# The first two slots of expert 0 are closed after five of six token blocks, and its weights are brought in during the sixth

**Trace summary.** One profiled execution on the slowest core, in us unless ns is written; L12 is line 12 of the kernel. 1 busy time (PEld: TensorE's weight loads), 2 busy tenths in 40 slices (PEclk: granted clock), 3 DMA queues, 4 the chain that ended last, 5 costly groups with the idle time before them and its releaser, 6 DMA issues.

```text
span 1045.0 us, 20899 instructions
## 1 busy us (share of the span) xinstructions
PE 991.8 (95%) x6545; PEld 865.1 (83%) x6546; DVE 513.8 (49%) x1137; ACT 347.7 (33%) x651; POOL 456.4 (44%) x378
## 2 busy tenths in 40 slices
PE   4999999999999999999999999995699999999994
PEld 3888888888899899898898998995588888888883
DVE  4888888888846435335354354344122222322221
ACT  3777777777711211211211111111122222222220
POOL 4866977778302002113012021005585756647640
PEclk9999999999999999999999999998799999999998
DMA  7676467673453320300200200007898887887600
GB/s 246 225 244 205 160 219 234 238 232 97 110 180 85 111 61 1 86 7 30 61 0 30 60 0 30 1 1 286 267 393 268 256 277 249 252 268 245 233 32 20
DMA packets 62700, 156.73 MB, mean 150 GB/s; under 512 B 11070, under 2 KB 23486, under 8 KB 58432
## 3 DMA queue, kind: packets, MB, share of 16 engines
q1 hardware_dynamic: 42640, 79.30, 24.7%
q0 software_dynamic: 16992, 71.33, 19.1%
q10 hardware_dynamic: 3024, 5.53, 1.8%
HBM read 139.78 MB, written 17.66 MB: 151 GB/s over the span
## 4 chain that ended last, share of the span: by engine, by line
PE 89%; DMA 2%; issue 1%; DVE 1%; POOL 1%; ACT 0%; SPq 0%; DVEq 0%; POOLq 0%; ACTq 0%
PE psum L763 20%; PE psum L771 18%; PE psum L917 12%; PE psum L897 12%; PE psum L675 8%; PE psum L707 8%; PE psum L689 7%; PE psum L907 2%; PE psum L832 1%; PE psum L886 1%; DMA routed<-pad_rows 1%; PE psum L824 1%; DMA w_sb<-w_experts 1%; DMA routed<-rows,slot 0%; POOL w_sb L594 0%
## 5 line engine op out<-in xcount | busy, mean ns | idle before, releaser
L594 POOL TENSOR_TENSOR w_sb<-w_raw,w_sb 128x1024 f32 (+1 forms) x64 | 151.0, 2383 | 89.7 <-DMA w_sb<-w_experts 88.8
L1201 DVE TENSOR_TENSOR g<-psum,tanh 128x384 f32<-128x384 f32 x96 | 53.5, 557 | 210.8 <-ACT tanh L1006 210.7
L1006 ACT ACTIVATE tanh<-psum 128x384 f32<-128x384 f32 x96 | 47.2, 492 | 281.0 <-PE psum L763 281.0
L763 PE MATMUL psum<-x_hi,win_hi 128*128 128x384 f32 x384 | 132.5, 345 | 0.0
L763 PE MATMUL psum<-x_hi,win_lo 128*128 128x384 f32 x384 | 129.4, 337 | 0.0
L763 PE MATMUL psum<-x_lo,win_hi 128*128 128x384 f32 x384 | 129.1, 336 | 0.0
L897 PE MATMUL psum<-w_sb,xt_hi 128*128 x368 | 119.8, 407 | 1.8 <-DVE xt_lo L1348 1.8
L948 ACT ACTIVATE prob<-psum,negmax 128x576 f32<-128x576 f32 x144 | 101.1, 740 | 56.5 <-DVE negmax L1113 56.5
L1130 DVE SCALAR_TENSOR_TENSOR prob<-psum,thr,prob 128x576 f32<-128x576 f32 x144 | 112.0, 816 | 13.1 <-DVE thr L1121 6.0
L675 PE MATMUL psum<-klo,qst 128*128 128x288 f32 x320 | 102.0, 338 | 17.1 <-DVE qst L1165 12.8
L917 PE MATMUL psum<-w_sb,ht_hi 128*128 x368 | 115.7, 396 | 1.7 <-DVE ht_lo L1354 1.7
(11 more groups left out here) (153 smaller groups left out, 1723.3 us busy)
## 6 DMA issues: line engine op xcount, KB each, us to landing
w_raw<-w_experts SPq DMA_DIRECT2D x64, 512.0 KB, 4.9
w_sb<-w_experts POOLq DMA_DIRECT2D x32, 1024.0 KB, 9.1
raw<-qk SPq DMA_DIRECT2D x16, 640.0 KB, 4.5
khi<-qk POOLq DMA_DIRECT2D x16, 640.0 KB, 7.1
qst<-qk POOLq DMA_DIRECT2D x16, 576.0 KB, 9.3
xr<-routed ACTq DMA_DIRECT2D x21, 257.0 KB, 5.6
raw<-q_packed SPq DMA_DIRECT2D x16, 288.0 KB, 6.2
x_t<-xpair SPq DMA_DIRECT2D x16, 288.0 KB, 2.2
```

Of the source, the lines that this page charges most:

```text
L594: pool.tensor_tensor(w_sb[:, columns(o + EW, CH)], raw_part[:, n * CH:n * CH + CH], w_sb[:, columns(o, CH)], ALU.subtract).then_inc(wlo_re ...
L763: last = pe.matmul(hps[f % 2], w[:, o:o + P], x[:, c, :], start=c == 0 and n == 0, stop=c == DC - 1 and n == 2)
```

**Starting point.**

- median of 3 runs: 1049.21 us (1047.6 to 1049.79)
- profiled execution: its own time: 1046.58 us
- profiled execution: span: 1045.0 us
- TensorE busy in the span: 991.8 us (95%)
- mean granted clock: 0.984 of full
- last logits product of the sixth block ends: 720.87 us
- table complete (VectorE): 729.5 us
- first slot's rows land, second slot's rows land: about 735.6 us, 748.48 us
- TensorE busy without a gap from: 750.8 us

**Computes.**

```python
# q, k, v: (4, 8, 576, 64); scores below max - 0.02 are left out of the softmax
attn_out = _attn_ref(q, k, v, tau)
x = attn_out.transpose(0, 2, 1, 3).reshape(2304, 512)
h = x @ w_in                        # 512 x 2048
x = (h - np.tanh(h)) @ w_out        # 2048 x 512
logits = x @ w_gate                 # 8 experts
e_idx = np.argmax(logits, axis=1)
gate_w = softmax(logits)[arange, e_idx]
eom = sigmoid(x @ w_output_gate)
for e in range(8):                  # top-1 experts, 512 x 1024 and 1024 x 512
    mask = e_idx == e
    ye = np.maximum(x[mask] @ w1[e], 0.0) @ w2[e]
    out[mask] = gate_w[mask, None] * eom[mask, e, None] * ye
```

**Change tried.** Slots 0 and 1 always hold the first 256 rows of expert 0. When the ranks of the fifth block are known, its count is known too; 256 pad rows are stored from there on, and if the count is below 256, the rows of the sixth block begin at row 256 (`shift`), which the counts for the table take in. The rows of the two slots are read once five blocks are scattered. The first dense weights are kept in order of their output chunk and the weight buffer of the experts is laid over them in another order, so that expert 0's first weights are loaded and split from the middle of the sixth block on. On TensorE the ranks and the total of the sixth block now come behind the hidden product of slot 0; the table is awaited ahead of slot 2. Slots are now at most 27 in place of 25.

```diff
-    SLOTS = TOKENS // P + E - 1
+    EARLY = 2
+    SLOTS = TOKENS // P + E - 1 + EARLY
...
+        x_hi, x_lo = [sbw("x_hi0", [P, DC, TB], f32r)], [sbw("x_lo0", [P, DC, TB], f32r)]
...
-            load_raw(0, 0)
+                    sp.dma_start(into[:, o:o + CH], w_experts[e][:, part * EH + o:part * EH + o + CH]).then_inc(wraw_loaded[part][n], 16)
+
+            load_raw(0, 0, w1_raw, None)
 
             for k in range(2, BLOCKS):
                 sp.wait_ge(h_ready, FC * (k - 1) + 3)
                 load_x(sp, k)
 
-
-            sp.wait_ge(glo_ready, BLOCKS * FC)
-            load_raw(0, 1)
-            sp.wait_ge(pads_known, 1)
+            load_raw(0, 1, w1_raw, 0)
+
+            sp.wait_ge(early_known, EARLY)
+            for n in range(EARLY):
+                r = sp.value_load(table[0:1, T_EARLY + n:T_EARLY + n + 1], min_val=0, max_val=E * REGION - P)
+                sp.dma_start(routed[bass.ds(r, P), :], pad_rows[:, :]).then_inc(early_stored, 16)
+            sp.wait_ge(early_stored, 16 * EARLY)
+            sp.wait_ge(scattered, 16 * BT * (BLOCKS - 1))
+            sp.dma_start(xr[0][:, :], routed[0:P, :]).then_inc(xr_loaded[0], 16)
+            sp.wait_ge(h_ready, BLOCKS * FC)
+            sp.dma_start(xr[1][:, :], routed[P:2 * P, :]).then_inc(xr_loaded[1], 16)
+            for n in range(PIECES):
+                sp.wait_ge(wlo_ready[1], n + 1)
+                sp.dma_start(w1_raw[:, n * CH:n * CH + CH], w_experts[1][:, n * CH:n * CH + CH]).then_inc(wraw_loaded[0][n], 16)
 
             def pad(e):
                 r = sp.value_load(table[0:1, T_PAD + e:T_PAD + e + 1], min_val=0, max_val=E * REGION - P)
-                sp.dma_start(routed[bass.ds(r, P), :], pad_rows[:, :]).then_inc(pads_stored[min(e, 1)], 16)
-
-            FIRST_PADS = 3
-            pad(0)
-            for e in range(1, E):
+                sp.dma_start(routed[bass.ds(r, P), :], pad_rows[:, :]).then_inc(pads_stored[min(e // FIRST_PADS, 1)], 16)
+
+            sp.wait_ge(pads_known, 1)
+            for e in range(FIRST_PADS + 1):
                 pad(e)
-                if e == FIRST_PADS:
-
-                    sp.wait_ge(pads_stored[0], 16)
-                    sp.wait_ge(scattered, 16 * BT * BLOCKS)
-                    sp.dma_start(xr[0][:, :], routed[0:P, :]).then_inc(xr_loaded[0], 16)
+            sp.wait_ge(pads_stored[0], 16 * FIRST_PADS)
+            sp.wait_ge(scattered, 16 * BT * BLOCKS)
             sp.wait_ge(table_ready, 2)
-            sp.wait_ge(pads_stored[1], 16 * (E - 1))
-            load_rows(sp, 1, 1)
-            with sp.Fori(1, E) as e:
-                load_raw(e, 0)
-                load_raw(e, 1)
+            sp.wait_ge(meta_ready, 1)
+            sp.wait_ge(xt_done, 1)
+            load_rows(sp, 2, 0)
+            for e in range(FIRST_PADS + 1, E):
+                pad(e)
+            sp.wait_ge(pads_stored[1], 16 * (E - FIRST_PADS))
+            sp.wait_ge(meta_ready, 2)
+            sp.wait_ge(xt_done, 2)
+            load_rows(sp, 3, 1)
+            load_raw(1, 1, w2_raw, None)
+            with sp.Fori(2, E) as e:
+                load_raw(e, 0, w1_raw, 0)
+                load_raw(e, 1, w2_raw, 1)
...
-            scatter_rows(BLOCKS - 2)
-
 
             def load_hi(e, s, part, pieces=(0, 1)):
 
                 for n in pieces:
                     o = part * EH + n * (EH // 2)
-                    pool.dma_start(w_sb[:, columns(2 * s * EW + o, EH // 2)], w_experts[e][:, o:o + EH // 2]).then_inc(whi_loaded[part][n], 16)
+                    pool.dma_start(w_sb[:, columns(s * EH + 2 * part * EW + n * (EH // 2), EH // 2)], w_experts[e][:, o:o + EH // 2]).then_inc(whi_loaded[part][n], 16)
 
             def split_lo(e, s, part, pieces=range(PIECES)):
 
-                raw_part = (w1_raw, w2_raw)[part]
+                raw_part = w1_raw if part == 0 or isinstance(e, int) and e == 0 else w2_raw
                 for n in pieces:
                     if n % (PIECES // 2) == 0:
                         pool.wait_ge(whi_loaded[part][n // (PIECES // 2)], 16 * e + 16)
                     pool.wait_ge(wraw_loaded[part][n], 16 * e + 16)
-                    o = 2 * s * EW + (part * EH + n * CH)
+                    o = s * EH + (2 * part * EW + n * CH)
                     pool.tensor_tensor(w_sb[:, columns(o + EW, CH)], raw_part[:, n * CH:n * CH + CH],
                                        w_sb[:, columns(o, CH)], ALU.subtract).then_inc(wlo_ready[part], 1)
 
+            last_block = FC * (BLOCKS - 1)
+
+            def in_pause(f, part, n):
+
+                pool.wait_ge(glo_ready, last_block + f + 1)
+                split_lo(0, 0, part, (n,))
+
+            pool.wait_ge(h_ready, last_block + FC // 2)
+            load_hi(0, 0, 0)
+            in_pause(FC // 2, 0, 0)
+            in_pause(FC // 2 + 1, 0, 1)
+            pool.wait_ge(y_ready, last_block + FC // 2)
+            load_hi(0, 0, 1)
+            in_pause(FC // 2 + 2, 0, 2)
+            in_pause(FC // 2 + 3, 0, 3)
+            in_pause(FC - 4, 1, 0)
+            scatter_rows(BLOCKS - 2)
+            in_pause(FC - 2, 1, 1)
+            in_pause(FC - 1, 1, 2)
+            in_pause(FC - 1, 1, 3)
             pool.wait_ge(h_ready, BLOCKS * FC)
-            load_hi(0, 0, 0)
-            load_hi(0, 0, 1, (0,))
-            split_lo(0, 0, 0, (0, 1))
+            load_hi(1, 1, 0)
+            pool.wait_ge(early_stored, 16 * EARLY)
             scatter_rows(BLOCKS - 1)
             pool.wait_ge(table_ready, 2)
-            split_lo(0, 0, 0, (2, 3))
-            pool.wait_ge(xr_loaded[0], 16)
-            load_hi(0, 0, 1, (1,))
-            split_lo(0, 0, 1)
+            split_lo(1, 1, 0, (0, 1))
+            pool.wait_ge(xr_loaded[0], 32)
             pool.wait_ge(y_ready, BLOCKS * FC)
-            pool.wait_ge(xr_loaded[1], 16)
-            load_hi(1, 1, 0)
             load_hi(1, 1, 1)
-            split_lo(1, 1, 0)
+            split_lo(1, 1, 0, (2, 3))
             split_lo(1, 1, 1)
...
-                    o = c * FF + f * P
+                    o = (f * DC + c) * P
...
+                if early:
+                    last = pe.matmul(rps[:, BT * E:BT * E + E], ones[:, :], counts[:, BT, :], start=True, stop=True)
                 last.then_inc(ranks_done, 1)
...
-                            ranks(k - 1)
+                            ranks(k - 1, closing)
...
-            ranks(BLOCKS - 1)
-
-            pe.wait_ge(lg_read, BLOCKS)
-            pe.matmul(lps[:, 0:E], ones[:, :], counts[:, BT, :], start=True, stop=True).then_inc(total_done, 1)
-
-
-            pe.wait_ge(table_ready, 2)
-            pe.wait_ge(slot_ready, BLOCKS)
 
             def expert(i, part):
 
-                at = lambda section: table[0:1, bass.ds(section + i, 1)]
+                if isinstance(i, int) and i < EARLY:
+                    pe.wait_ge(wlo_ready[part], PIECES)
+                    return 0
...
             transpose_x(0, 0)
             expert_hidden(0)
+            ranks(BLOCKS - 1)
+            pe.wait_ge(lg_read, BLOCKS)
+            pe.matmul(lps[:, 0:E], ones[:, :], counts[:, BT, :], start=True, stop=True).then_inc(total_done, 1)
             transpose_x(1, 1)
             transpose_h(0)
-            with pe.Fori(0, (SLOTS - 1) // 2) as j:
+            expert_hidden(1)
+            expert_down(0)
+            transpose_h(1)
+            pe.wait_ge(table_ready, 2)
+            pe.wait_ge(slot_ready, BLOCKS)
+            transpose_x(2, 0)
+            expert_down(1)
+            used = pe.value_load(table[0:1, T_USED:T_USED + 1], min_val=E, max_val=SLOTS)
+            expert_hidden(2)
+            transpose_x(3, 1)
+            transpose_h(2)
+            with pe.Fori(0, (SLOTS - 3) // 2) as j:
                 for s in (1, 0):
-                    i = 2 * j + 2 - s
+                    i = 2 * j + 4 - s
...
-            gate_exponentials(BLOCKS - 1)
...
+            x_hi_part(0)
+            gate_exponentials(BLOCKS - 1)
+            relus(0)
+            x_hi_part(1)
+            h_hi_part(0)
+            relus(1)
+            h_hi_part(1)
+            x_hi_part(2)
...
+            next_rows(4, 0)
+            relus(2)
+            x_hi_part(3)
+            next_rows(5, 1)
+            h_hi_part(2)
...
+                if isinstance(k, int) and k == BLOCKS - 1:
+                    dve.wait_ge(shift_ready, 1)
+                if early:
+                    before_it = rps[0:1, BT * E:BT * E + 1]
+                    dve.tensor_scalar(short[:, :], rps[:, BT * E:BT * E + 1], -1.0, float(EARLY * P), ALU.mult, ALU.add).then_inc(short_ready, 1)
+                    for m in range(EARLY):
+                        dve.tensor_scalar(table[0:1, T_EARLY + m:T_EARLY + m + 1], before_it, float(m * P), None, ALU.add).then_inc(early_known, 1)
...
+                    dve.wait_ge(short_ready, 1)
+                    dve.tensor_scalar(shift[:, 0:1], short[:, :], 0.0, None, ALU.max).then_inc(short_ready, 1)
+                    dve.wait_ge(short_ready, 2)
```

(121 more changed lines are left out.)

60 lines of the change are left out of this document (19 added, 41 removed).

**Predicted.** TensorE was taken to bound the expert stage, with idle time just ahead of it; 18 us won at the transition, less 2 us for slot 3's rows and 1 us for the clock, gave 1034 us, 8 in 10 between 1028 and 1041.

**Outcome.** About level: a run takes 0.48% less time than it did.

The kernel after takes 1043.29 us (median of 8 runs, 1040.93 to 1044.50), the kernel before, run beside it, 1047.57 us (8 runs). The ratio is 0.9952, with a 95% interval of 0.9936 to 0.9969: faster, but by 0.5% where 1.5% was forecast.

What follows compares the result with a forecast made beforehand.

Steps and rivals of the forecast that it cites:

- TensorE's idle time sets the transition: From 720 to 750 us TensorE was said to be idle for 18.5 us, mostly ended by the gathered rows.
- two slots of ready rows fill it: During routing, scatter and pads, TensorE was to get two hidden products and a down product, 16.7 us of work.
- The sum for the transition: Dense blocks to experts: down 1 ends at 751.5 us, against 769.8 for the same work before; 18 us before deductions.
- 2 for the fourth slot's rows: Deduction at the transition: 2 us because slot 3's rows wait for the later pads.
- 1 for the clock: Deduction at the transition: 1 us for a TensorE clock that may dip in the shorter pauses.
- a lead at 770 us is a lead at the end: Expert stage: the 18 us won at the transition, less 2 and 1 us, was carried to the kernel's end.
- busy all the time: Expert stage: TensorE bounds it, busy without pause from 750 us on, with products of 5.60 and 5.50 us.
- no slot is added: Expert 0 fills three slots before and still does with its first 256 rows padded, so no slot is added.
- The fear that padding costs expert 0 a further slot: Expert 0: padding adds a 12.4 us slot, late ranks eat the rest, about 1052 us; slower by over 0.2%: 0.03.
- the splits in the sixth block: Last dense block: GpSimd's splits were to run beside VectorE work that has slack; no size given.

**Why the forecast was too good.**

**The outcome's main cause.** The transition from the dense blocks to the experts became 13.9 us shorter (the fourth slot's hidden product starts at 762.76 us in place of 776.70), but two things behind it took 11.0 us back, and the span fell by 3.0 us only. First, GpSimd's stream of split weights for experts 2 to 7 had nothing in reserve at one point before, and it did not move as far as TensorE: 7 us at its two ends, 11.2 us where TensorE ran into it. That wait, the half clock behind it and a late output scatter cost 6.6 us. Second, the table and GpSimd's loop grew by two slots that nobody uses, and GpSimd walks through them behind the last output: 4.4 us. With the wait for raw weights and the further loop iteration both taken away (and expert 1's low part of its second weights left out) the kernel took 1033.51 us, a ratio of 0.9876 to the kernel before, against 0.9952 for the change as it is.

**That TensorE's idle time sets the transition, and that two slots of ready rows fill it: right.** The forecast had TensorE idle for 18.5 us between 720 and 750 us and mostly waiting for gathered rows. It is now busy there for 25.5 us in place of 11.5, and its wait for gathered rows fell from 14.6 us to 0.7.

**The sum for the transition, 18 us less 2 for the fourth slot's rows and 1 for the clock: nearly right.** It was 13.9 us and not 15. The second slot's down product ended at 753.9 us, 16.0 us ahead of the kernel before where the forecast had 751.5 and 18; the fourth slot's rows then cost 2.1 us. The part most off was the clock. Slot 0's hidden product started at 723.00 us, as forecast, but took 8.21 us and not 5.60; the clock granted from 722 to 728 us was 0.50, the lower of its two levels (1.2 GHz). So the last ranks came at 731.2 us and not at about 729, and rows and pads with them.

**That a lead at 770 us is a lead at the end: wrong, and this is the step that failed.** The forecast took "busy all the time" from the profile before as a property of the expert stage. It was true only at that timing. The other stream is GpSimd's, one half expert after another: ask for the rounded half, wait 4 to 8 us, split for 9.45 us, write an output tile. Twelve requests lie between 779.91 and 985.00 us in the kernel before, and between 772.97 and 978.06 in the kernel after, 205.1 us for eleven cycles in both, 18.6 us each, or 37.3 us an expert. TensorE's own work is 20 slots of 12.4 us for seven experts, 35.4 us each. So the stream that feeds it was not the faster one; TensorE was not held up because it started late enough, and at the first half of expert 6 nothing was in reserve (split at 949.61 us, used at 949.95). Nothing in the change made a cycle shorter, and the first request could come only 6.9 us earlier, since GpSimd stood 11.9 us for expert 1's raw second weights, asked for behind the pads and the fourth slot's rows. Somewhat shorter waits for landings gave 4.3 us more up to expert 6 (split at 938.46 us), and TensorE, there 13.5 us earlier than before, waited 2.15 us. It ran that product at half clock for over 3 us (7.25 us, the next one 5.68). At 971 us it waited 1.44 us for a VectorE subtraction that stood behind an output whose buffer a scatter still held; the scatter had been asked for behind the weight requests. Its lead over the kernel before is 13.5 us at the 17th slot's hidden product, 11.2 at the 18th (the first of expert 6), 9.6 at the 19th, 7.9 at the 21st and 7.3 at the end.

With the raw weights asked for ahead of the wait for the pads, and GpSimd's loop one iteration shorter, TensorE began the fourth slot at 763.39 us, nearly as early, did not wait at expert 6, whose first half was split 2.4 us earlier, and from the fourth slot on lost 1.1 us in place of 6.6 (1034.53 us, ratio 0.9886). That shows the cause. The earlier request alone brought 2 us (1040.40 us), which is not clear of noise: in its trace the late waits were gone, but the fourth slot's product started 2.2 us later and ran at the lower clock (7.80 us). Making the low part without the raw weights brought TensorE's time from the fourth slot on from 261.4 to 256.2 us (254.8 before).

**That no slot is added: right for the work, wrong for the loop.** 23 slots are computed before and after. But the loops are written for the largest number, which went from 25 to 27. On GpSimd that is one more iteration, and it stands behind everything: from the last output scatter's issue to the wait for its landing it was 3.6 us before and 8.1 us after. With the iteration taken out alone the kernel took 1036.64 us (ratio 0.9896), and that piece was back at about 3.6 us. The forecast named unused slots nowhere; the diff shows them in one constant.

**The fear that padding costs expert 0 a further slot: not borne out.** 23 slots run in both; the 1052 us that the forecast gave for that case has no sum behind it. Nor did the splits in the sixth block slow it: TensorE is busy for 10.00 of 10.00 us in each ten from 680 to 710 us, before and after.

**What stays open.** The late waits differ from run to run (one run of the kernel with the short loop took 1043.81 us, the others 1034.60 to 1037.91), and in the trace of that run the waits for the weights' landings up to expert 6 add up to 59.4 us, against 53.9 in the kernel after, with the first request at the same time. Why the same loads land later in one run than in another is not shown. The two kernels in which the late waits were gone and the loop was short each had all their runs within 1.4 us.

**What to carry to other kernels.**

An engine that is busy without a gap need not be the slower of two streams; it may only have started late enough. Before a gain at its start is carried to its end, find the place where the stream that feeds it is closest behind being needed, read the reserve there, and ask by how much the change moves that stream's first request. A larger upper bound of a loop with conditions costs time even where every added pass is skipped, if the engine that makes the last wait walks through it. A request put early in a full queue can move the loss to whatever it overtakes.

**What the hardware showed that was not expected.**

A skipped pass is dear on GpSimd. In the kernel after, one read of the slot table takes 0.29 us and the register work behind it 0.15 us; two further unused slots, with two reads and a handful of conditions each, cost 4.4 us. The reads behind the last output, kernel after:

```profile
L656 POOLq FUSED_REGOPS  x10: 51/147/147, 1026.2 to 1032.8; - x10
L656 POOLq TENSOR_LOAD <-table x7: 284/292/333, 1025.8 to 1032.5; - x7
```

The conditions themselves are short: the compare-and-branch of the first of them takes 45 ns, three times in that stretch, and the others there 40 to 45 ns. The Trainium skill (Advanced Engine Details and Errata, Control Flow Timing) gives about 108 ns for one; the rows here are below that, and the measurement decides. On TensorE's queue the medians are 68 ns for one condition of its loop and 216 ns for another.

TensorE's clock fell sooner than the forecast had it. In the kernel after, the granted clock by stretch (busy, clock, DMA share, GB/s):

```profile
720.00:721.00 1.00, 1.00 (x10) 1.00 1.10 414
721.00:722.00 1.00, 0.41 (x4) 0.70 1.05 418
722.00:723.00 1.00, 0.00 (x1) 0.50 1.04 397
723.00:724.00 1.00, 1.00 (x3) 0.50 1.06 418
...
726.00:728.00 2.00, 2.00 (x6) 0.50 0.12 45
728.00:729.00 1.00, 1.00 (x6) 0.88 0.00 0
```

Up to 721.4 us the engine ran logits products of 16 columns and small transposes, which count as busy, and then stood for 1.6 us. The mean of 0.70 in the microsecond from 721 puts the fall at about the start of that pause, not behind it. The full clock came back within 728 to 729 us, the engine having been busy since 723. The Trainium skill (TensorE: Matmul & The Clock Gate, Part 1) says that the gate follows how busy the engine has been recently. The trace agrees for the rise; for the fall the busy share of the profile does not show it, since it is 1.00 from 720 to 721 us.
